# Chunk loop of the delta-rule attention stage: Python-unrolled code replaced by a hardware loop on each engine

**Profiler page.** The page is one execution under the profiler, slowest core; times in us unless marked ns, Lnnn a source line. Parts: engine busy times, 40 slices in busy tenths (PEclk is TensorE's granted clock), DMA queues, the critical chain, the costliest instruction groups (busy, mean ns, idle before and its releaser), DMA issues. The chain is left out here.

```text
span 1145.9 us, 27558 instructions
## 1 busy us (share of the span) xinstructions
PE 1040.5 (91%) x10998; PEld 891.4 (78%) x10998; DVE 642.9 (56%) x1051; ACT 495.4 (43%) x1007; POOL 403.4 (35%) x333
## 2 busy tenths in 40 slices
PE   3899999999999985999999999999993799999997
PEld 2788888888888874787887878788781688888886
DVE  5677787777778744544353343534435555444555
ACT  3555555565555534443343333424321444433333
POOL 5656555645645601005040140503203522312223
PEclk9698889998888997999999999999995799999999
DMA  9323333322330006201010100100001722444423
GB/s 150 62 46 71 70 75 77 61 50 51 76 70 16 17 16 207 83 1 55 0 55 0 44 11 0 55 0 28 0 0 52 252 93 99 137 165 165 162 89 107
DMA packets 135377, 79.29 MB, mean 69 GB/s; under 512 B 78414, under 2 KB 126038, under 8 KB 135286
## 3 DMA queue, kind: packets, MB, share of 16 engines
q1 hardware_dynamic: 132886, 73.27, 23.8%
q10 hardware_dynamic: 2400, 4.72, 1.1%
HBM read 63.03 MB, written 14.94 MB: 68 GB/s over the span
## 5 line engine op out<-in xcount | busy, mean ns | idle before, releaser
L1170 DVE SCALAR_TENSOR_TENSOR m_act_r<-m_act_r,m_sb_col 128x512 f32<-128x512 f32 x96 | 84.3, 878 | 143.9 <-ACT m_act_r L1097 143.9
L1488 POOL TENSOR_TENSOR e_w_lo<-e_w_raw,e_w_hi 128x384 fp32r<-128x384 f32 x64 | 72.9, 1146 | 176.8 <-ACT e_w_hi L1510 176.8
L1097 ACT ACTIVATE m_act_r<-m_hid 128x512 f32<-128x512 f32 x96 | 57.1, 595 | 141.8 <-PE m_hid L1215 139.9
L1173 DVE SCALAR_TENSOR_TENSOR m_g_lo<-m_act_r,m_sb_col,m_g_hi 128x512 fp32r<-128x512 f32 x96 | 75.5, 786 | 76.0 <-ACT m_g_hi L1100 76.0
L1215 PE MATMUL m_hid<-m_x_hi,m_w_hi 128*128 128x512 f32 x288 | 113.2, 393 | 4.8 <-DVE m_x_lo L1158 4.8
L1045 POOL TENSOR_TENSOR m_sq<-m_x_f 128x512 f32<-128x512 f32 x15 | 15.2, 1042 | 281.7 <-ACT m_x_f L1107 281.7
L1100 ACT ACTIVATE m_g_hi<-m_act_r,m_sb_col 128x512 fp32r<-128x512 f32 x96 | 69.5, 724 | 102.7 <-DVE m_act_r L1170 102.7
L1215 PE MATMUL m_out<-m_g_hi,m_w_hi 128*128 128x512 f32 x288 | 112.7, 391 | 0.2
L1215 PE MATMUL m_hid<-m_x_lo,m_w_hi 128*128 128x512 f32 x288 | 112.9, 392 | 0.0
L1215 PE MATMUL m_hid<-m_x_hi,m_w_lo 128*128 128x512 f32 x288 | 112.8, 392 | 0.0
L1215 PE MATMUL m_out<-m_g_hi,m_w_lo 128*128 128x512 f32 x288 | 112.1, 389 | 0.0
(11 more groups left out here) (225 smaller groups left out, 2660.5 us busy)
## 6 DMA issues: line engine op xcount, KB each, us to landing
e_w_raw<-in_moe_w_dram SPq DMA_DIRECT2D x64, 384.0 KB, 7.0
a_b_rows<-in_beta_dram SPq DMA_DIRECT2D x48, 128.0 KB, 3.6
e_x_raw<-x2T_scratch SPq DMA_DIRECT2D x8, 768.0 KB, 4.7
out_dram<-e_acc SPq DMA_DIRECT2D x7, 768.0 KB, 3.6
a_k_raw<-in_k_dram SPq DMA_DIRECT2D x24, 192.0 KB, 4.0
a_q_raw<-in_q_dram SPq DMA_DIRECT2D x48, 96.0 KB, 2.9
a_v_raw<-in_v_dram SPq DMA_DIRECT2D x24, 192.0 KB, 3.7
xT_scratch<-a_y_T SPq DMA_DIRECT2D x48, 96.0 KB, 2.0
```

The costliest lines, as they stand in the source:

```text
L1097: nc.scalar.activation(act_r[:, f % RING, :], hid[f % RING][:, :], ACT.Relu).then_inc(s["relu_ready"], 1)
L1170: nc.vector.scalar_tensor_tensor(out=r, in0=r, scalar=sb_col[:, 0:1], in1=r, op0=ALU.mult, op1=ALU.mult).then_inc(s["sq_ready"], 1)
L1173: nc.vector.scalar_tensor_tensor(out=g_lo[:, f % RING, :], in0=r, scalar=sb_col[:, 1:2], in1=f32(g_hi[:, f % RING, :]), op0=ALU.add, op1=A ...
L1488: nc.gpsimd.tensor_tensor(w1_lo[:, :, c], w1_raw[:, :, c], f32(w1_hi[:, :, c]), ALU.subtract).then_inc(s["w1_lo_ready"], 1)
```

**Starting point.**

| what | value |
|---|---|
| median of 3 runs | 1147.66 us (1147.29 to 1148.84) |
| profiled execution, its own time | 1147.66 us |
| profiled execution, span of the trace | 1145.9 us |
| instructions in the trace | 27558 |
| TensorE matmul busy | 1040.5 us (91%), 10998 matmuls |
| VectorE / ScalarE / GpSimd busy | 642.9 / 495.4 / 403.4 us |
| mean granted TensorE clock | 0.937 |

**Computes.**

```python
def _attn_ref(q, k, v, beta) -> np.ndarray:
    B, H, S, D = q.shape            # 4, 8, 768, 48
    k_n = k / (np.linalg.norm(k, axis=-1, keepdims=True) + 1e-06)
    state = np.zeros((B, H, D, D), dtype=np.float32)
    y = np.zeros_like(q)
    for t in range(S):
        kt, vt, bt = (k_n[:, :, t], v[:, :, t], beta[:, :, t, None])
        y[:, :, t] = np.einsum('bhd,bhde->bhe', q[:, :, t], state)
        v_old = np.einsum('bhde,bhd->bhe', state, kt)
        state = state + bt[:, :, :, None] * np.einsum('bhd,bhe->bhde', kt, vt - v_old)
    return y.astype(np.float32)

def reference(**kwargs):
...
    attn_out = _attn_ref(**attn_kwargs)
...
    x = _moe_ref(x=x, **moe_kwargs)
    return _moe2_ref(x=x, **moe2_kwargs)
```

**Change tried.** In the programs of all five engines the Python loop over chunks becomes a hardware loop of that engine. The loop has five iterations of two phases each on the four compute engines (four iterations on SyncE, which issues the transfers). Its code is there once, and c is a register: wait values and the addresses that depend on c are computed at run time. The phases before and behind the loop keep constants. The operations, their order and the waits are the same.

```diff
@@ -185,7 +185,7 @@
             load_next(0, 0)
-            for c in range(NC - 2):
+            with sp.Fori(0, NC - 2) as c:
                 load_next(1, c)
                 store_y(0, c)
                 load_next(0, c + 1)
@@ -315,7 +315,7 @@
             phase(None, None, (0, 0))
             phase((0, 0), None, (1, 0))
-            for c in range(NC - 1):
+            with gp.Fori(0, NC - 1) as c:
                 phase((1, c), (0, c), (0, c + 1))
                 phase((0, c + 1), (1, c), (1, c + 1))
             phase((1, NC - 1), (0, NC - 1), None)
@@ -452,7 +452,7 @@
-            for c in range(NC - 1):
+            with act.Fori(0, NC - 1) as c:
...
@@ -649,7 +649,7 @@
-            for c in range(NC - 1):
+            with dve.Fori(0, NC - 1) as c:
...
@@ -923,7 +923,7 @@
-            for c in range(NC - 1):
+            with pe.Fori(0, NC - 1) as c:
...
```

**Predicted.** The prediction took TensorE to bound the time where the change acts. It added 24 us for register steps and 12 us for back edges and took off 4 us for the clock: 32 us more, so 1180 us, range 1153 to 1225.

**Effect.** The edit cost 1.3% of the run time.

The changed kernel took 1163.19 us (median of 6 runs, 1160.08 to 1165.12) beside 1148.23 us for the kernel before (6 runs): a ratio of 1.0128, 95% interval 1.011 to 1.0145. The profiled execution took 1159.56 us, its span is 1157.8 us, 11.9 us longer than that of before. The dense stage's first matmul, m_hid, starts at 460.6 us where it started at 447.8, so the attention stage holds all of it (12.8 us) and the two stages behind it none. Of the 15.0 us between the two medians the profiled execution, the shortest of the changed kernel, shows 11.9; where the other 3 us lie no trace of these runs shows.

A forecast was written before the change was run, and what follows sets the result against it.

The forecast's parts named there:

- Back edges: TensorE's loop in the attention stage: four taken back edges fetch the body's start again, 3 us each on the path, 12 us.
- Register steps on TensorE: Attention-stage phases: computing wait counts and addresses adds an unhidden 0.04 us a group, 2.4 us a phase, 24 us in ten.
- The steps that the prediction looked at: Expert loop, VectorE's queue: register steps of 0.33, 0.19, 0.32, 0.19 and 0.18 us, including memory loads; plain additions should cost less.
- Register steps on VectorE and ScalarE: Looped phases of the attention stage: these steps mostly hide under the operation that runs; no time added in the sum.
- A rest for TensorE raises the granted clock: Attention stage: the granted clock, 0.86 to 0.95, may rise where TensorE rests; 4 us taken off.
- The strongest way to the other side: Looped stage: register steps hide entirely, loop start at hand, idle time raises the clock, 1145 us; chances 0.05 faster, 0.08 same.

**Why the outcome came about, and where the prediction failed.**

**The main cause.** The loop costs TensorE a stall of about 3 us at each taken back edge, in which the code at the head of a long loop body is fetched. The trace of the changed kernel has four such gaps, 3.20, 2.62, 2.64 and 3.34 us, 11.8 us in all, against a span longer by 11.9 us. In each, one packet of TensorE's instruction queue starts 1.0 to 1.5 us after the branch and takes 0.9 to 1.6 us, and the first matmul follows 1.6 to 1.8 us after its end; matmuls that are still queued cover about the first 1 us. With the loop on TensorE alone the ratio was 1.0088 and with it on the other four engines 1.0006; with one taken back edge in place of four it was 1.0039; with a prefetch hint for that branch, and everything else of the change in place, 0.9991 (0.9982 to 1.0001). The changed kernel itself gave 1.0128 in one set of runs and 1.009 in another; what makes them differ is open.

**What fetches and what doesn't.** The Trainium skill, "Runtime: NRT & Kernel Launch", section "Instruction fetch mechanics", says that a taken branch to a target outside the sequencer's small window of code forces a fetch by DMA before execution goes on; the four gaps and the run with the hint agree. The dense stage has a hardware loop on TensorE too (line 1232), with 299 matmuls in its body and five taken back edges, and runs without such a gap:

```profile
L1232 PEldq COMPARE_BRANCH  x6: 76/208/237, 528.7 to 869.5; - x6
...
core 0: us, PE busy (x), PEclk, DMA share, GB/s
473.00:873.00 400.00, 399.21 (x1752) 1.00 0.07 24
...
q8 instruction: 3, 0.05, 0.1%
q14 instruction: 5, 0.04, 0.0%
```

(The two last rows are the instruction queues from 460 to 860 us.) The branches last at most 0.24 us, TensorE is busy for 399.2 of 400 us, and all engines together fetched 0.09 MB. The expert loop, with 168 matmuls in its body, has branches of at most 0.22 us. In the attention stage of the changed kernel all engines together fetched 1.25 MB, more than the 1.18 MB of the unrolled code. The excess is TensorE's: its queue, q8, went from 64 packets to 73, and just as high with the loop on TensorE alone, while the queue of the others, q14, fell from 16 to 6, as it did with the loop on those four alone. So the body of 1328 matmuls was fetched anew in every iteration. A body cut to 920 matmuls still had gaps of 2.60 to 3.17 us at loop heads. Size is thus the likely difference, with its bound between 299 and 920 matmuls, but no run put the same body on both sides of it. The same section gives TensorE 128 KiB for code, 2048 instructions. An estimate by that figure, each matmul and each weight load taken as one instruction, would have the cut body (920 of each and 133 other instructions, 1973) just fit; the measurement says that it was fetched again.

**Point by point.**

- *Back edges: four of 3 us on the path, 12 us.* Right in the mechanism, and 11.8 us were measured. That the size came out so closely is in part luck: it was taken from the landing times of data transfers, 2.0 to 3.6 us, while the fetch packet itself takes 0.9 to 1.6 us and the rest is time before and behind it. The body has 1328 matmuls, not some 1500.
- *Register steps on TensorE: 0.04 us exposed in each of some sixty groups a phase, 24 us in ten phases.* This term failed, and with it the sum: without it, and without the 4 us taken off for the clock, the same working gives 1160 us. Its size in the runs is nothing that can be measured: with all register steps and a prefetch hint at the loop's head the ratio is 0.9991, and waits before the solve's matmuls (a_solve) put down to issue stay at 7.3 us in 22, the value of the unrolled kernel. Two things were missed. One: there are few such steps, and they are short. The loop body of TensorE has 65 register instructions for some 120 groups, at 0.032 to 0.053 us each, 2.2 us an iteration or 11 us in five if nothing hid them. Two: they do hide, under matmuls that are queued. The steps that the prediction looked at, 0.32 and 0.19 us, are a load of a value from memory and the register step behind it; register arithmetic on the same queues takes 0.04 to 0.07 us.
- *Register steps on VectorE and ScalarE hide under the running operation.* Right: 1.0006 with the loop on all engines but TensorE.
- *A rest for TensorE raises the granted clock and returns 4 us.* Wrong in sign. Up to the dense stage the mean granted clock fell, 0.89 to 0.87, and TensorE's busy time there grew from 380.4 to 386.5 us, 6.1 us more for the same matmuls. The other traces with four such gaps have 385.7 and 388.5 us, that with one gap 383.6, those with none (the hint, or the loop on the other four engines) 382.5 and 381.9. The clearest place is behind the first gap, which ends at 120.97 us: from 119 to 137 us the clock is 0.53, before the change 0.81. Around the third gap:

```profile
257.50:259.50 2.00, 2.00 (x16) 1.00 0.00 0
259.50:262.00 2.50, 0.07 (x2) 1.00 0.50 104
262.00:264.00 2.00, 1.79 (x18) 0.77 0.88 159
264.00:266.00 2.00, 2.00 (x52) 0.50 0.60 115
266.00:268.00 2.00, 1.74 (x58) 0.88 0.56 112
```

The columns are the stretch, TensorE's busy time with its matmuls, the granted clock, and the DMA share and rate. TensorE worked at 1.00 (2.4 GHz) before it stopped, and is at 0.50 (1.2 GHz) within 2 us behind the gap. The kernel before falls to 0.50 too at this place of the phase, behind a wait for VectorE at 256.9 us, so most of this low stretch isn't the gap's own.

- *What came back.* Not the clock but another wait. While TensorE stood still, VectorE went on, so that TensorE's wait for a_l_small, which VectorE makes, fell from 12.3 us in 11 to 8.7 us in 8, and all its idle time outside the gaps by 5.1 us. Gaps (11.8), slower matmuls (6.1) and this (-5.1) are the 12.8 us by which the stage grew. The sum closes because busy and idle time make up the stage; what caused the last two terms is argued, and no run separates them.
- *The strongest way to the other side: register steps hide entirely, the loop head is at hand, 1145 us.* It didn't happen in the changed kernel, for the head wasn't at hand. It is what the prefetch hint made of it: 1147.1 us, though not by a higher clock (0.88 in the stage, 0.89 before the change).

**What to carry to other kernels.**

Before an unrolled stage is put into a hardware loop, count the matmuls of the body on the busiest engine: with 1328, and still with 920, each taken back edge stopped TensorE for about 3 us, with 299 it did not. In a trace, look at how long the loop's branch lasts: at least 3.3 us here where code was fetched, about 0.2 us where it was not. A prefetch hint at the loop's head took the whole of it away, and gave the short program at the time of the unrolled one. Register waits are no reason against a loop: in ten phases of sixty groups they cost nothing that could be measured; and on the engines that weren't the bottleneck here neither did the loop.

**What was not expected of the hardware.**

- The looped code moved more instruction bytes than the unrolled code, 1.25 MB against 1.18 MB up to the end of the attention stage: this loop body isn't kept from one iteration to the next. With the hint the bytes nearly stayed (1.20 MB) and only the waiting went.
- In a doubled body (two chunks an iteration) the one gap took 4.22 us, longer than any of those of the single body (2.62 to 3.34 us). The fetch in it took 2.29 us instead of 0.9 to 1.6, with another packet of the same queue under way; that the one delayed the other is likely, not shown.
- The stalls brought TensorE no higher clock: behind the first, of 3.20 us, it was granted 0.53 from 119 to 137 us, where the kernel before had 0.81.
